# Scaling exp in PSUM, a transposed phi, and an activation that works one tile ahead

### What does this kernel compute?

```python
scores = where(causal, -1e9, q @ k.T / sqrt(D))
a = exp(scores - scores.max(-1)); a /= a.sum(-1) + 1e-9
phi = lambda x: where(x > 0, x, exp(x) - 1) + 1
mem = (phi(q) @ M_prev) / (phi(q) @ z_prev + 1e-6)
g = sigmoid(beta)
x = g * mem + (1 - g) * (a @ v)             # then 2304 x 512
h = x @ w1_in                                # first projection
y = where(h >= 1, h, where(h <= -1, 0, (h + 1)**2 / 4)) @ w1_out
h = y @ w2_in                                # second projection
out = (max(h, 0) + alpha * min(h, 0)) @ w2_out
```

### Which lines change?

- Exp writes back into its PSUM bank. Each tile is scaled on its own from PSUM into SBUF, and the bank comes free after the scaling, no longer after the exp.
- phi is made from a transposed q. A matmul with a matrix of z gives the norm in the same layout; a reciprocal over 128 x 576 and a product on GpSimd follow. GpSimd also multiplies M by the gate, makes both parts of k and the rest of q.
- The weight splits of w1_in come later, at pairs 2 to 6. The fill steps are spread otherwise (48 per pair as before).
- The order of the blocks of tokens changes: the short block is now the last one of the feed and the second one of the activation.
- Activation: a clip (VectorE), a square (ScalarE) and a maximum (VectorE) replace half-up, square and maximum. VectorE also makes the rest of g, which GpSimd made before. Splits of w2_out move from VectorE to GpSimd, and part of them into the second projection.

```diff
-ORDER = [0, 1, 2, 4, 3]
-ORDER2 = [4, 0, 1, 2, 3]
+ORDER = [0, 1, 2, 3, 4]
+ORDER2 = [0, 4, 1, 2, 3]
-LEFT = STEPS * FED - 2
+LEFT = STEPS * FED
...
+                def times_recip(p):
+                    pool.wait_ge(s_recip, p + 1)
+                    pool.tensor_tensor(phi[p % 2][:], phi[p % 2][:], norm[:], ALU.mult).then_inc(s_phin, 1)
...
-                    act.activation(prob_tile(i), score(i), ACT.Exp, bias=low[:, i:i + 1],
+                    act.activation(score(i), score(i), ACT.Exp, bias=low[:, i:i + 1],
                                    accum_out=total[:, i:i + 1]).then_inc(s_exp, 1)
...
+                def invert_norm(p):
+                    dve.wait_ge(s_turn_sb, USE["tail", p] + 1)
+                    dve.reciprocal(norm[:], norm[:]).then_inc(s_recip, 1)
...
+                    dve.tensor_scalar(prob_tile(i), score(i), total_inv[:, i:i + 1], column,
+                                      ALU.mult, ALU.mult).then_inc(s_scaled, 1)
...
-                    after(pe, s_exp, NT * p + FREED[i])
+                    after(pe, s_scaled, NT * p + FREED[i])
...
+            def clip(dve, n):
+                t = size2(n)
+                dve.wait_ge(s_hload[n % H_RING], 16 * (n // H_RING + 1))
+                after(dve, s_g, n - 1)
+                dve.tensor_scalar(part[:, n % 2, 0:t], h_in[:, n % H_RING, 0:t], -1.0, 1.0, ALU.max, ALU.min)\
+                   .then_inc(s_part, 1)
+
+            def square(act, n):
+                u = part[:, n % 2, 0:size2(n)]
+                act.wait_ge(s_part, n + 1)
+                act.activation(u, u, ACT.Square, bias=half_col[:, 0:1], scale=0.5).then_inc(s_square, 1)
+
+            def larger(dve, n):
                 t = size2(n)
                 g = h_in[:, n % H_RING, 0:t]
                 dve.wait_ge(s_square, n + 1)
-                dve.scalar_tensor_tensor(g, g, 0.0, u, ALU.max, ALU.max).then_inc(s_g, 1)
+                dve.tensor_tensor(g, g, part[:, n % 2, 0:t], ALU.max).then_inc(s_g, 1)
...
                 for n in range(EARLY, NH):
                     k, f = divmod(n, FT)
                     if n + 1 < NH:
-                        half_up(act, n + 1)
+                        square(act, n + 1)
                     round_g(act, n)
...
+                clip(dve, EARLY)
+                for n in range(EARLY, NH):
                     k, f = divmod(n, FT)
-                    activate(dve, n)
+                    larger(dve, n)
+                    if n + 1 < NH:
+                        clip(dve, n + 1)
+                    rest_of_g(dve, n)
```

More of the change, by code:

```diff
@@ L180, in fused_kernel @@
             k_lo = [sb(f"k_lo{i}", [P, 2, S], F32R) for i in range(2)]
[L181 to L184, removed]
+            q_pair = sb("q_pair", [P, S])
+            expneg = sb("expneg", [P, S])
+            phi = [sb(f"phi{i}", [P, S]) for i in range(2)]
+            norm = sb("norm", [P, S])
             v_nat = [sb(f"v_nat{i}", [P, KT, 2, D]) for i in range(2)]
-            m_diag = [sb(f"m_diag{i}", [P, P]) for i in range(2)]
-            z_row = sb("z_row", [P, 2, D])
-            phiT = [sb(f"phiT{i}", [P, S]) for i in range(2)]
+            mz = [sb(f"mz{i}", [P, 2, P]) for i in range(2)]
             prob = sb("prob", [P, PROB_AT[NT]])
@@ L201, in fused_kernel @@
             total_inv = sb("total_inv", [P, 32])
[L202 to L205, removed]
+            eps_col = sb("eps_col", [P, 32])
             beta_in = sb("beta_in", [P, 32])
@@ L294, in attend_sync @@
                     sp.dma_start(q_raw[:, a], qT_in[0, :, a]).then_inc(s_first_q[a], 16)
-                load_q_nat(0)
+                load_q_pair(0)
                 sp.dma_start(beta_in[:, 0:H], beta.partition_broadcast(P)).then_inc(s_beta, 16)
-                load_z(0)
+                load_vm(0)
                 load_k(1)
                 load_q(1)
[L300 to L303, removed]
+                load_q_pair(1)
+                load_k(2)
+                load_q(2)
+                load_q_pair(2)
+                for p in range(PAIRS):
+                    first, last = chunks(p)
                     if live(p + 1):
@@ L307, in attend_sync @@
                         spill_h(sp, 4 * (p - 4) - 1)
+                    for f in range(first, (first + last) // 2):
+                        load_w(f)
                     if p >= 4:
                         spill_h(sp, 4 * (p - 4))
-                    if live(p + 2):
-                        load_z(p + 2)
+                    if live(p + 3):
+                        load_k(p + 3)
                     if p >= 4:
                         spill_h(sp, 4 * (p - 4) + 1)
[L314 to L318, removed]
+                    for f in range((first + last) // 2, last):
+                        load_w(f)
                     if p >= 4:
@@ L381, in split_w @@
                                        ALU.subtract).then_inc(s_wlo, 1)
-                for p in range(-2, PAIRS):
-                    if live(p + 1):
[L385 to L391, removed]
-                        negatives(p + 2)
[L393 to L396, removed]
+                rest_of_first_k(0)
+                rest_of_first_k(1)
+                negatives(0)
+                for p in range(-1, PAIRS):
+                    first, last = chunks(p)
+                    if live(p + 1):
+                        gate_m(p + 1)
+                    if live(p + 2):
+                        negatives(p + 2)
+                        split_k(p + 2)
+                    for f in range(first, (first + last) // 2):
+                        split_w(f)
+                    if live(p + 1):
+                        times_recip(p + 1)
+                    for f in range((first + last) // 2, last):
+                        split_w(f)
+                    if live(p + 2):
+                        if last:
+                            pool.wait_ge(s_wlo, last)
+                        rest_of_q(p + 2)
             def attend_scalar(act):
@@ L405, in round_q @@
                     after(act, s_score, NT * (p - 1))
[L406 to L411, removed]
+                    act.activation(q_hl[p % 2][:], q_raw[:], ACT.Copy).then_inc(s_qhi, 1)
                 def exps(p, i):
                     act.wait_ge(s_low, NT * p + i + 1)
[L415 to L420, removed]
-                    act.activation(prob_tile(i), score(i), ACT.Exp, bias=low[:, i:i + 1],
+                    act.activation(score(i), score(i), ACT.Exp, bias=low[:, i:i + 1],
                                    accum_out=total[:, i:i + 1]).then_inc(s_exp, 1)
@@ L449, in tails_out, with norm_out @@
                     if live(p + 1):
-                        ins = act.activation(phiT[(p + 1) % 2][:, MAIN:S], turn(use)[:, P:P + TAIL], ACT.Copy)
+                        ins = act.activation(norm[:, MAIN:S], turn(use)[:, P:P + TAIL], ACT.Identity,
+                                             bias=eps_col[:, 0:1])
                     ins.then_inc(s_turn_sb, 1)
-                def phi_out(p):
+                def norm_out(p):
                     use = USE["phi", p]
                     act.wait_ge(s_turn, use + 1)
-                    act.activation(phiT[p % 2][:, 0:MAIN], turn(use), ACT.Copy).then_inc(s_turn_sb, 1)
+                    after(act, s_phin, p)
+                    act.activation(norm[:, 0:MAIN], turn(use), ACT.Identity, bias=eps_col[:, 0:1])\
+                       .then_inc(s_turn_sb, 1)
                 def round_x(p, half):
@@ L511, in attend_scalar @@
                     if ahead:
[L512 removed]
+                        norm_out(p + 1)
+                    if two_ahead:
+                        exp_neg(p + 2)
+                    if ahead:
                         exps(p + 1, 4)
@@ L522, in attend_vector @@
             def attend_vector(dve):
-                for m in range(PROB_AT[NT] - TAIL, PROB_AT[NT], TAIL):
-                    dve.memset(prob[:, m:m + TAIL], 0.0).then_inc(s_zero, 1)
+                dve.memset(prob[:, PROB_AT[NT] - TAIL:PROB_AT[NT]], 0.0).then_inc(s_zero, 1)
+                dve.memset(eps_col[:], 1e-6).then_inc(s_zero, 1)
                 def make_gate():
@@ L535, in make_gate @@
                     for a in range(2):
-                        dve.tensor_copy(rest2[a * D:a * D + D, 0:HP], rest[a * D:a * D + D, a:H:2])\
-                           .then_inc(s_gate, 1)
-                    dve.wait_ge(s_gate, 6)
+                        rows = slice(a * D, a * D + D)
+                        dve.tensor_copy(rest2[rows, 0:HP], rest[rows, a:H:2]).then_inc(s_gate, 1)
+                        dve.tensor_copy(gate2[rows, 0:HP], gate[rows, a:H:2]).then_inc(s_gate, 1)
+                    dve.wait_ge(s_gate, 8)
                 low_half = slice(D, P)
@@ L583, in lows, with normalise @@
                     dve.tensor_reduce(low[:, i:i + 1], score(i), AX.X, ALU.max, negate=True).then_inc(s_low, 1)
-                def normalise(p, g):
-                    tiles = GROUPS[g]
```

(138 more changed lines are left out.)

188 lines of the change are left out of this document (73 added, 115 removed).

### What does the profiler show before the change?

One profiled execution on the slowest core, in us unless ns is written; L12 is line 12 of the kernel. 1 busy time (PEld: TensorE's weight loads), 2 busy tenths in 40 slices (PEclk: granted clock), 3 DMA queues, 4 the chain that ended last, 5 costly groups with the idle time before them and its releaser, 6 DMA issues.

```text
span 1105.2 us, 14309 instructions
## 1 busy us (share of the span) xinstructions
PE 1016.5 (92%) x5328; PEld 826.2 (75%) x5328; DVE 595.4 (54%) x940; ACT 441.5 (40%) x915; POOL 391.7 (35%) x303
## 2 busy tenths in 40 slices
PE   2766799999999996999999997899999999999998
PEld 1554577777777776788888875688888888888897
DVE  4888777877766620117999977522332232332232
ACT  3455566656666543325565554311211211121111
POOL 6434334322223105206888852222122122222222
PEclk9888899999999999999999999999999999999999
DMA  5432334444333125424434433100100010010010
GB/s 183 129 116 97 102 132 141 137 153 138 122 115 122 63 72 157 139 101 133 134 124 128 145 118 116 58 1 1 39 1 1 1 39 1 1 39 1 1 39 20
DMA packets 49124, 92.69 MB, mean 84 GB/s; under 512 B 5536, under 2 KB 13728, under 8 KB 49056
## 3 DMA queue, kind: packets, MB, share of 16 engines
q1 hardware_dynamic: 49056, 91.78, 25.2%
HBM read 68.17 MB, written 23.59 MB: 83 GB/s over the span
## 4 chain that ended last, share of the span: by engine, by line
PE 78%; DVE 11%; ACT 4%; DMA 3%; issue 2%; POOL 1%; SPq 0%; ACTq 0%
PE psum L1010 18%; PE psum L991 18%; PE psum L167 15%; PE psum L988 13%; PE psum L685 3%; DVE prob L599 3%; PE psum L675 3%; PE psum L730 2%; PE psum L737 2%; DMA w_stage<-in_w_out 2%; PE psum L668 1%; DVE low L583 1%; DVE total_eps L590 1%; DVE wb_lo L849 1%; PE psum L720 1%
## 5 line engine op out<-in xcount | busy, mean ns | idle before, releaser
L906 POOL TENSOR_TENSOR g_lo<-h_in,g_hi 128x512 fp32r<-128x512 f32 (+1 forms) x160 | 210.6, 1321 | 410.3 <-ACT g_hi L901 410.2
L901 ACT ACTIVATE g_hi<-h_in 128x512 fp32r<-128x512 f32 (+1 forms) x160 | 94.2, 589 | 392.1 <-PE psum L991 274.8
L1110 DVE TENSOR_SCALAR part<-psum,alpha_in 128x512 f32<-128x512 f32 (+1 forms) x80 | 55.8, 697 | 254.2 <-PE psum L1010 254.2
L167 PE MATMUL psum<-x_hi,wa_hi 128*128 128x512 f32 (+1 forms) x320 | 127.6, 399 | 11.3 <-ACT stage L139 11.2
L988 PE MATMUL psum<-g_hi,wb_hi 128*128 128x512 f32 (+1 forms) x320 | 120.0, 375 | 16.0 <-POOL g_lo L906 13.4
L893 DVE SCALAR_TENSOR_TENSOR part<-part 128x512 f32<-128x512 f32 (+1 forms) x80 | 84.9, 1061 | 88.2 <-ACT part L885 88.0
L421 ACT ACTIVATE prob<-psum,low 128x128 f32<-128x128 f32 (+1 forms) x144 | 79.6, 553 | 128.7 <-DVE low L583 128.7
L167 PE MATMUL psum<-x_lo,wa_hi 128*128 128x512 f32 (+1 forms) x320 | 126.8, 396 | 0.0
L167 PE MATMUL psum<-x_hi,wa_lo 128*128 128x512 f32 (+1 forms) x320 | 120.2, 376 | 0.0
L988 PE MATMUL psum<-g_hi,wb_lo 128*128 128x512 f32 (+1 forms) x320 | 118.5, 370 | 0.0
L988 PE MATMUL psum<-g_lo,wb_hi 128*128 128x512 f32 (+1 forms) x320 | 118.5, 370 | 0.0
(11 more groups left out here) (99 smaller groups left out, 1842.4 us busy)
## 6 DMA issues: line engine op xcount, KB each, us to landing
spill<-stage SPq DMA_DIRECT2D x64, 256.0 KB, 2.0
h_in<-spill SPq DMA_DIRECT2D x64, 256.0 KB, 2.6
q_raw<-in_qT SPq DMA_DIRECT2D x15, 640.0 KB, 4.2
k_raw<-in_kT SPq DMA_DIRECT2D x15, 576.0 KB, 3.6
w_stage<-in_w_out SPq DMA_DIRECT2D x32, 256.0 KB, 2.9
q_nat<-in_q_nat SPq DMA_DIRECT2D x16, 320.0 KB, 4.7
v_nat<-in_v_nat SPq DMA_DIRECT2D x16, 320.0 KB, 3.8
w_in_stage<-in_w_in SPq DMA_DIRECT2D x16, 256.0 KB, 2.8
```

Source lines behind the costliest of these rows:

```text
L167: mm = pe.matmul(hid1(n), w[:, f, c * P:c * P + P], x[:, c, at:at + t], start=step == 0, stop=step == STEPS - 1)
L901: act.activation(g_hi[:, n % G_RING, 0:t], h_in[:, n % H_RING, 0:t], ACT.Copy).then_inc(s_ghi, 1)
L906: pool.tensor_tensor(g_lo[:, n % G_RING, 0:t], h_in[:, n % H_RING, 0:t], g_hi[:, n % G_RING, 0:t].bitcast(F32), ALU.subtract).then_inc(s_g ...
L1110: dve.tensor_scalar(part[:, n % 2, 0:t], hid2(n), 0.0, alpha_in[:, f:f + 1], ALU.min, ALU.mult)\
```

### What were the times without the change?

| what | value |
|---|---|
| median of three runs | 1106.29 us (1105.6 to 1106.59) |
| profiled execution | 1107.04 us, span 1105.2 us |
| busy in the span | TensorE 92%, VectorE 54%, ScalarE 40%, GpSimd 35% |
| chain that ended last | TensorE 78%, VectorE 11%, ScalarE 4%, DMA 3% |
| TensorE busy, 30 to 126 us | 62.4 of 96 us |
| TensorE busy, 165 to 300 us | 133.5 of 135 us |
| TensorE matmuls, 600 to 640 us | 178 in 40 us (12 per tile: 2.7 us) |
| TensorE idle, 640 to 720 us | 13.0 of 80 us |
| the two VectorE passes of the activation, 590 to 680 us | 1196 and 1179 ns in the mean |
| the second value product of two pairs one after the other in the chain | at 75.34 and 99.55 us, 24.2 us apart |

### What happened to the run time?

Change in run time: +4.5%.

The changed kernel takes 1156.55 us (median of four runs, 1155.65 to 1157.71) against 1106.44 us: 1.0452 times as long, 95% interval 1.0434 to 1.0470. The forecast was 1098 us. The profiled execution took 1157.71 us, its span 1155.9 us; in it TensorE is busy 90%, VectorE 53%, ScalarE 37% and GpSimd 23%.

A forecast was written before the change was run, and what follows sets the result against it. It took VectorE and its ScalarE handshakes to bound the four unfilled pairs, with TensorE nearly full later. Unfilled pairs -14, filled pairs -12, feed -12 and activation +30 gave -8 us, so 1098 us, range 1066 to 1130.

The forecast's parts named there:

- about 1 us less in each of twelve filled pairs, -12 us: Attention with fill: each of twelve pairs gets about 1 us shorter, as prob tiles no longer wait in groups of three; -12 us.
- a sum of VectorE's time per pair: Attention: VectorE loses 2.11 us rest of q, norm chain and scaling from SBUF, and gains a reciprocal of about 3.5 us.
- the way to the other side: Filled pairs stay TensorE-bound (12 us), weight splits stretch the activation's cycle (15 us): 1125 us; chance of slower 0.40.
- Attention without fill: First four attention pairs, without projection work in their gaps: each gets 3 to 4 us shorter, -14 us.
- The order of blocks: Feed: a full block beside the weight splits and the short one after it saves about 12 us.
- The ring of the activation: Activation: clip, square, round, rest and larger follow one another, 2.9 to 3.4 us per full tile against 2.7; about +30 us.
- 25 + 18: Activation: 61 full tiles add about 25 us, 16 short ones and GpSimd's weight splits about 18 more.

### Why was the prediction wrong?

**The main cause.** Once per pair of heads VectorE makes a reciprocal over 128 x 576 (3.75 us). It stands in VectorE's list ahead of phi and the last row maxima and scalings of the pair's score tiles, and TensorE, which works in order, waits for them: 36.7 us in all in the twelve filled pairs, those whose gaps TensorE fills with steps of the first projection. With the reciprocal cut to 72 columns and nothing else changed the kernel took 1106.5 us instead of 1156.6. With a reciprocal of the same size, which nobody reads, put at that place of the kernel before, that one took 1165.3 us instead of 1106.0. Of the 50.0 us that the short reciprocal gave back, 36.8 lie in the filled pairs (329.2 us down to 292.4) and 11.8 in the four pairs without fill (the first fill at 102.3 us instead of 114.1).

**The step that failed** is "about 1 us less in each of twelve filled pairs, -12 us"; these pairs took 50.1 us more (329.2 us instead of 279.1). I had sized the reciprocal well (3.5 us forecast, 3.75 measured) and then entered it in a sum of VectorE's time per pair. The sum was not what bound these pairs. VectorE had idle time before (99.6 of 135 us busy) and has it after (90.7 of 135); what counts is the stretch from the start of the reciprocal to the end of the scaling of the seventh score tile (tile 6), 9.1 us in a filled pair of the trace, against the fill that TensorE has to do meanwhile, which ran out 3.2 us earlier. Nor could a shorter sum have helped: TensorE was full in these pairs before, 133.5 of 135 us busy at 23.3 us per pair. With the short reciprocal it was as full (133.4 us), and a pair took 24.2 us. So even without the wait this term would have been +13.3 us (292.4 us instead of 279.1) and not -12. In the forecast, that filled pairs stay bound by TensorE was only the way to the other side.

**The savings in that sum were not there either.** I took away the scaling from SBUF as dear and put in the one from PSUM as cheap. For 512 columns they took 855 and 810 ns in the mean, and for the nine tiles of a pair 5.9 and 5.8 us. And phi grew from 825 to 1985 ns, since GpSimd's product starts as soon as the reciprocal ends and the two meet. The rest of q and the norm chain that went were worth 1.7 and 1.4 us. By the mean times of its instructions from 165 to 300 us I estimate that VectorE's work per filled pair rose by about 1.5 us.

**Attention without fill: the number right, by luck.** I forecast 3 to 4 us less in each of four pairs, -14 us, and the trace shows -13.9 us up to the first fill (114.1 us instead of 128.0). But from one pair to the next it was only 0.7 us (23.8 us instead of 24.5 in the mean of three). 10.3 us came ahead of the second value product of the first pair. At the start of the kernel before, the exps stand in the chain behind a second load of q (12.11 to 17.25 us), and TensorE waits 10.5 us for them; in the chain of the changed kernel they do not, and the wait at that place is 3.5 us. No run isolates that. The reciprocal cost about 4 us per pair here too: with the short one the last two of these pairs took 19.8 and 19.2 us.

**The order of blocks: right in kind.** I forecast that a full block of tokens beside the splits of w1_out, with the short one after it, saves 12 us; the steps that remain after the attention took 8.3 us less (73.5 us instead of 81.8). TensorE's idle time there fell from 11.4 to 3.6 us, so there was less to gain than 12 us.

**The ring of the activation: right.** Clip, square, rounding, rest and maximum follow one another since ScalarE squares tile n+1 ahead of rounding tile n. I forecast 2.9 to 3.4 us per full tile (the terms of that sum, 0.68 x 2 to 3, 0.71 and 0.63, give 2.7 to 3.4) and +30 us in that stage; from 600 to 640 us it was 3.4 us per tile, and the stage took 22.7 us more. With the two calls of ScalarE exchanged the kernel took 1111.4 us, and the stage 197.5 us instead of 241.9, which shows the order as the cause. The ring thus cost 44.4 us, where I had 25 + 18; the waits of the old order that fell away were worth 21.7 us (219.2 - 197.5), where I had 13. That clip takes 0.42 us and the rest of g 0.69 us for 512 columns agrees with the Trainium skill, "VectorE: DVE Perf Modes", in its section on the perf-mode tier table: a float32 tensor_scalar in SBUF has a doubled mode there, a float32 tensor_tensor none.

**Sum.** The two losses are independent. With the reciprocal over 72 columns (504 go without it) and the exchanged calls together the kernel took 1063.0 us, so the rest of the change is worth about 43 us, and the reciprocal (50 us) and the ring (45 us) turn that into a loss of 50. In that run the first fill came 28.4 us earlier than before, the rest of the feed took 10.6 us less and the activation 21.7 us less, but the filled pairs 14.7 us more.

**What stays open.** Why a filled pair takes some 0.8 us more than before when the reciprocal is short is read from the traces only: TensorE's product for the norm takes 0.86 us in the chain where the transposes of phi took 0.44, the last score tile 1.33 us instead of 1.06, and 3.9 us in all are waits for the rest of q, which GpSimd makes now. Whether holding a bank until the scaling costs something of its own was not isolated: with the exp written to SBUF again the kernel took 1146.7 us, but there the scaling itself got slower. With the reciprocal put behind the scaling of tile 6 the kernel took 1154.0 us (ratio 1.0450); the wait moved to the memory term, as I read it, for GpSimd's product with the reciprocal. A place that costs nothing was not found.

### What carries over to other kernels?

An instruction that is long on an in-order engine is to be costed by the list behind it: find the next result that another engine waits for, and compare the way there with the work that the other engine has left. VectorE's share of busy time (67% from 165 to 300 us) does not show it. Where the engine that sets the time is already full, work taken from another engine saves nothing. Where two engines hand a tile to and fro, write one period out as a ring; exchanging two calls, so that the handover of the older tile goes first, was worth 45 us here.

### What did the hardware show unexpectedly?

- The reciprocal costs (3744 - 594) / (576 - 72) = 6.3 ns per column on VectorE, from 3744 ns for 576 and 594 ns for 72 columns; the small ones of the kernel before, 164 ns for 1 and 216 ns for 10 columns, had given 5.8 ns.
- After TensorE's wait of about 3.2 us its granted clock was at the lower level, 1.2 GHz, in some pairs, and not in others. Windows of the changed kernel (length, TensorE busy and count, weight loads, VectorE, ScalarE, GpSimd, granted clock, DMA share, GB/s), for each of two pairs the wait and then the last score tile:

```profile
205.60:208.70 3.10, 0.01 (x1) 0.00 (x0) 2.96 (x8) 2.61 (x7) 2.94 (x4) 1.00 0.00 0
208.70:211.10 2.40, 2.31 (x10) 2.17 (x10) 0.03 (x1) 0.30 (x1) 2.32 (x2) 0.52 0.00 0
...
234.40:237.60 3.20, 0.07 (x1) 0.00 (x0) 3.06 (x8) 2.63 (x7) 2.68 (x1) 1.00 0.00 0
237.60:239.90 2.30, 2.23 (x16) 2.03 (x17) 0.83 (x3) 0.31 (x2) 0.00 (x0) 1.00 0.78 211
```

  The eight matmuls of that tile took 2.29 us in the chain of the first pair and 1.33 us in that of the second. Three of the twelve filled pairs show the longer time. So a small part of the 50 us is this clock (0.97 in the mean from 165 to 300 us), which the short reciprocal gave back too (1.00). The Trainium skill, "TensorE: Matmul & The Clock Gate", Part 1 on the clock gate, says that the array runs at half its clock when it was idle; the first pair agrees, at 0.52, and the second, after as long a wait, stayed at 1.00.
- VectorE's instructions on SBUF stretched where GpSimd had just begun one of its own: phi over 576 columns took 1.99 us where GpSimd's product began 0.05 us ahead of it (203.42 and 203.47 us). It took 0.76 us at 10.12 us of the same run, where it began ahead of GpSimd's gating of M (10.25 us), and there that one took 0.87 us instead of 0.37. The maximum of the activation took 0.69 us, or 1.79 us where it met a weight split. A clip, with one input in SBUF, took 1.54 us instead of 0.42 beside a weight split in the run with the exchanged calls.
